# Score matmuls of the small levels, split over the two column halves of the TensorE array

## The chip, the cores and the metric

The kernel runs on one core of a Trainium2 chip. The metric is the device time of one execution in microseconds (us); lower is better. The trace used below is of one profiled execution of the kernel before the change.

## The reference, cut to what matters

The computation is a gated linear attention over 4 batches of 8 heads (768 tokens, head size 48), followed by a mixture of four experts and by a second feed-forward layer. The change touches the attention alone.

```python
f = 1.0 / (1.0 + np.exp(-f_logit))
for t in range(S):
    state = f[:, :, t, :, None] * state + np.einsum('bhd,bhe->bhde', k[:, :, t], v[:, :, t])
    y[:, :, t] = np.einsum('bhd,bhde->bhe', q[:, :, t], state)
...
for e in range(E):                      # x: 3072 tokens x 384
    h = np.maximum(x @ w1[e], 0.0)
    out += p[:, e:e + 1] * (h @ w2[e])
...
h = (x @ w1) * (x @ w2) @ w3            # second layer
return h @ w_out
```

## The kernel before, in words

**Attention in levels.** The 768 tokens of a head are cut into 6 chunks of 128. Two heads are worked on together, a pair: 48 rows of the first head at partitions 0 to 47, 48 of the second at 64 to 111, so that operands have 112 partitions. There are 16 pairs, 4 for each batch. Inside a chunk the decay between a query and a key is built up in seven levels, with blocks of 1, 2, 4, 8, 16, 32 and 64 tokens (`LEVELS`). At a level of block size s the chunk is cut into blocks of 2s tokens; queries in the right half of a block meet keys in the left half of the same block. TensorE makes the products, VectorE (DVE) multiplies queries and keys with the decays of this level (L819, L821) for the next one, and picks the wanted entries out of the products by a mask into `scores` (L840). GpSimd (POOL) makes the next level's decays (L978).

**The score matmul of a level (L564).** For each of the 6 chunks there is one full fp32 matmul: the stationary operand is the chunk's keys (112 partitions x 128 columns), the moving operand the right-half queries of both heads (112 x 128), the result 128 keys x 128 queries in PSUM. A level takes two PSUM banks, three chunks in each (`ring`, three banks; while the first batch is worked on also the two `hps` banks). Each fp32 matmul of the program stands in the trace as two weight loads (PEld) and two matmuls (PE), so that a level is 12 and 12 records. Of a result only the blocks on the diagonal are read. For block sizes up to 32 a block of 2s tokens lies within one half of the chunk, so that the products of keys of one half with queries of the other are masked out.

**Order of the work.** Each engine runs one list of instructions in the order of `plan`, which `schedule` writes. First comes the attention of batch 0, two pairs interleaved, together with the product `w34` of two weight matrices (L454 to L456, `acc<-w_half`). From some 150 us on the experts run, in steps of 9 matmuls into `hps` (stage `first`, x times weights) and 9 into `acc` (stage `second`), of 384 moving columns each and in fp32r. After each step the plan takes one step of the next batch's attention: one level, or the transposes of the keys (L575), the state update (L586) or the outputs (L602, L606). So TensorE has one level between two stretches of 18 wide matmuls. The attention of the last batch is over near 1050 us, after which only expert and feed-forward steps are left.

**Waits.** A level's matmuls wait for the decayed queries and keys (`qk_scaled`) and for the bank's earlier user; `level_done` then releases L819 on DVE. At the start DVE clears `f_sb`, `qqk_sb` and the two `scores` tiles (L784 to L788), and then waits for the loads of the first pair.

Of the kernel before, what the change touches and what calls it, by code (L numbers as in the profile page):

```python
# [12 lines left out]
P = 128  # L13
LEVELS = [1, 2, 4, 8, 16, 32, 64]
NL = len(LEVELS)
HALF = P // 2
# [216 lines left out]
def build(nc, qT, kT, fT, q_nat, k_nat, v_nat, probs, w1, w2, m2w1, m2w2, w3T, w_out, masks_in, ident_in, own_head_in, outT):  # L233
# [5 lines left out]
    ROWS = 64 + D  # L239
# [4 lines left out]
    HC = CH // 2  # L244
# [14 lines left out]
    with ExitStack() as ctx:  # L259
# [7 lines left out]
        def signal(name, events, step=1):  # L267
            return Signal(nc, ctx, name, events, step)

        def flat(t):  # L270
            return t[:, :, :].rearrange("p a b -> p (a b)")
# [32 lines left out]
        hps = [ctx.enter_context(nc.psum_tensor(f"hps{i}", [P, 512], F32)) for i in range(2)]  # L304
        ring = [ctx.enter_context(nc.psum_tensor(f"ring{i}", [P, 512], F32)) for i in range(NR)]
# [3 lines left out]
        def slot_of(n):  # L309
            return n if n < 3 else (n - 3) % 2  # L310
# [10 lines left out]
        bank_of, bank_user_before, hps_user = {}, {}, {}  # L321
# [67 lines left out]

        probe_set = signal("probe_set", [()])  # L390
        heads_zeroed = [signal(f"heads_zeroed{i}", [()]) for i in range(3)]
        scores_zeroed = signal("scores_zeroed", [(0,), (1,)])
        qk_scaled = signal("qk_scaled", [(n, 1 if stage == "qk_scale" else 2 * LEVELS[rest[0]])
                                         for stage, args in plan if stage in ("qk_scale", "level")
# [41 lines left out]
        def wait_bank(eng, use):  # L436

            before = bank_user_before[use] if use in bank_user_before else use
            if before is None:
                return  # L440
            kind, *args = before
            if kind == "level":
                eng.wait_ge(selected.sem, selected.at(*args))
            elif kind == "k_turn":
                eng.wait_ge(kT_copied.sem, kT_copied.at(*args))
            elif kind == "update":
                eng.wait_ge(state_done.sem, state_done.at(args[0], 0))
            elif kind == "y":
                eng.wait_ge(y_added.sem, y_added.at(*args))
            else:  # L450
                eng.wait_ge(x_lo_made.sem, x_lo_made.at(*args))

        def products(eng, bank, l_hi, l_lo, r_hi, r_lo, start, stop):
            eng.matmul(bank, l_hi, r_hi, start=start, stop=False)  # L454
            eng.matmul(bank, l_hi, r_lo, start=False, stop=False)  # L455
            return eng.matmul(bank, l_lo, r_hi, start=False, stop=stop)  # L456
# [91 lines left out]
        def tensor_program(pe):  # L548
            for stage, args in plan:
                if stage == "level":  # L550
                    n, li = args
                    size, slot = LEVELS[li], slot_of(n)
                    QQK = slots[slot][0]
                    K = QQK[:, 2, :]
                    pe.wait_ge(qk_scaled.sem, qk_scaled.at(n, size))
                    if li == 0:
                        pe.wait_ge(k_loaded[slot].sem, k_loaded[slot].at(n, 1))
                    for t in range(2):
                        wait_bank(pe, ("level", n, li, t))
                    right = QQK[0:ROWS, 0:2, :].rearrange("p t (c m two i) -> p t c m two i", c=CH, two=2, i=size)  # L560
                    for c in range(CH):
                        j = c % HC
                        out = bank_of["level", n, li, c // HC][:, j * P:(j + 1) * P].rearrange("p (t m i) -> p t m i", t=2, i=size)
                        mm = pe.matmul(out, K[0:ROWS, c * P:(c + 1) * P], right[:, :, c, :, 1, :], start=True, stop=True)  # L564
                    mm.then_inc(level_done.sem, 1)
                elif stage == "k_turn":
                    n, = args
                    K = slots[slot_of(n)][0][:, 2, :]
# [9 lines left out]
                elif stage == "update":  # L578
                    n, = args
# [5 lines left out]
                    for c in range(CH - 1):  # L585
                        mm = pe.matmul(bank_of["update", n][0:ROWS, c * UD:(c + 1) * UD], kT_sb[n % 2][:, c, :],  # L586
                                       vy_sb[:, c, hp * UD:(hp + 1) * UD], start=True, stop=True)
                    mm.then_inc(update_done.sem, 1)
                elif stage == "y":
                    n, = args  # L590
# [5 lines left out]
                    for t in range(2):  # L596
                        wait_bank(pe, ("y", n, t))
                        bank = bank_of["y", n, t]
                        for j in range(HC):
                            c = t * HC + j  # L600
                            if c:
                                pe.matmul(bank[:, j * UD:(j + 1) * UD], q_b[0:ROWS, c - 1, :], state[0:ROWS, c - 1, :],  # L602
                                          start=True, stop=False)
                            for a in range(2):
                                vc = slice((2 * hp + a) * D, (2 * hp + a + 1) * D)
                                mm = pe.matmul(bank[:, (2 * j + a) * D:(2 * j + a + 1) * D], sc[:, c, a, :], vy_sb[:, c, vc],  # L606
                                               start=c == 0, stop=c == 0 or a == 1)
# [9 lines left out]
                elif stage == "w34_product":  # L617
                    ft, part = args
                    (wo_hi, wo_lo), (w3_hi, w3_lo) = wr
                    bank = acc[ft % KT][:, 0:DM]  # L620
# [4 lines left out]
                    for k in range(part * FT // 2, (part + 1) * FT // 2):  # L625
                        lc, rc = ft % 3 * F + k * P, k * DM
                        mm = products(pe, bank, w3_hi[:, lc:lc + P], w3_lo[:, lc:lc + P],
                                      wo_hi[:, rc:rc + DM], wo_lo[:, rc:rc + DM], k == 0, k == FT - 1)
                    if part:
                        mm.then_inc(w34_done.sem, 1)  # L630
                elif stage == "first":
                    t, = args
                    b, g, tb, ft = steps[t]
                    half, fl = divmod(ft, FH)
                    hi, lo = wr[half]
                    xh, xl, cols = (x_hi, x_lo, slice(tb * TB, (tb + 1) * TB)) if g < E else (x2_hi, x2_lo, slice(0, TB))
                    for which in range(1 if g < E else 2):
# [16 lines left out]
                        for k in range(KT):  # L654
                            if ft == 0 and g == 0:
                                pe.wait_ge(x_lo_made.sem, x_lo_made.at(b, k, tb))
                            if ft == 0 and g == E and which == 0:
                                pe.wait_ge(x2_lo_made.sem, x2_lo_made.at(b, tb, k))
                            wc = which * W_A + k * FH * P + fl * P
                            mm = products(pe, hps[bank_no][:, 0:TB], hi[:, wc:wc + P], lo[:, wc:wc + P],  # L660
                                          xh[:, k, cols], xl[:, k, cols], k == 0, k == KT - 1)
# [4 lines left out]
                elif stage == "second":  # L666
                    t, = args
                    b, g, tb, ft = steps[t]
                    half, fl = divmod(ft, FH)
# [4 lines left out]
                    for m in range(KT):  # L674
# [14 lines left out]
                        mm = products(pe, acc[m][:, 0:TB], w_hi, w_lo, hi[:, :], lo[:, :], ft == 0, ft == FT - 1)  # L689
# [91 lines left out]
        def vector_program(dve):  # L781
            for stage, args in plan:
                if stage == "begin":
                    dve.memset(table_probe[:, :], 0.0).then_inc(probe_set.sem, 1)  # L784
                    dve.memset(f_sb[0][:, :], 0.0)
                    dve.memset(flat(qqk_sb[0]), 0.0).then_inc(heads_zeroed[0].sem, 1)
                    for i in range(2):
                        dve.memset(scores[i][:, :, :, :], 0.0).then_inc(scores_zeroed.sem, 1)  # L788
                elif stage == "diag_sum":
                    b, c = args  # L790
# [5 lines left out]
                elif stage == "qk_scale":  # L796
                    n, = args
# [8 lines left out]
                elif stage == "level":  # L806
                    n, li = args
# [4 lines left out]
                    m = S // (2 * hb)  # L812
                    v = QQK[0:ROWS, :, :].rearrange("p t (m two i) -> p t m two i", two=2, i=hb)
                    ends = f[0:ROWS, :].rearrange("p (m two i) -> p m two i", two=2, i=hb)[:, :, :, hb - 1:hb]
                    left, right = ends[:, :, 0, :], ends[:, :, 1, :]
# [18 lines left out]
                    for t in range(2):  # L834
                        if li:
                            dve.wait_ge(selected.sem, selected.at(n, li - 1, t))
                        out = scores[n % 2][:, t * HC:(t + 1) * HC, :, :].rearrange(
                            "p c a (m two i) -> p (c a) m two i", two=2, i=hb)[:, :, :, 1, :]
                        data = bank_of["level", n, li, t][:, 0:HC * P].rearrange("p (c m i) -> p c m i", c=2 * HC, m=mb)
                        dve.copy_predicated(out, mask, data).then_inc(selected.sem, 1)  # L840
                elif stage == "update":
                    n, = args
# [16 lines left out]
                elif stage == "y":  # L859
                    n, = args  # L860
# [47 lines left out]
                elif stage == "activate" and steps[args[0]][1] == E:  # L908
                    t, = args
# [6 lines left out]
                elif stage == "h_low":  # L916
                    t, = args
# [14 lines left out]
                elif stage == "second" and steps[args[0]][3] == FT - 1:  # L932
                    b, g, tb, _ = steps[args[0]]
                    cols = slice(tb * TB, (tb + 1) * TB)
                    for m in range(KT):
                        xa, bank = x2_acc[:, m, cols], acc[m][:, 0:TB]
# [88 lines left out]
        @block.vector  # L1025
        def _(eng):
            vector_program(eng)

        @block.tensor
        def _(eng):  # L1030
            tensor_program(eng)
# [28 lines left out]
```

## Time and profile before

| what | value |
|---|---|
| median of 3 runs (lowest, highest) | 1470.7 us (1470.59, 1471.96) |
| the profiled execution's own time | 1470.88 us |
| its span in the trace | 1469.1 us |
| busy PE / PEld / DVE / ACT / POOL | 96% / 95% / 48% / 25% / 34% |
| mean granted clock of TensorE | 0.994 of full speed |

The profiled execution took 1.8 us more than its span, and its time is within 0.2 us of the median. The busy time of PE is a union over matmuls that are pipelined and whose ends are modelled: the mean time of one matmul is longer than the distance from one start to the next, and that distance is what a matmul costs in a stream. On merged lines of the timeline the number behind the start is the length of the whole group, "x12" its count.

### The profile page before, as it was taken

How to read it: one execution, taken by the hardware profiler on the slowest of the kernel's cores; microseconds unless marked ns; L12 is line 12 of the kernel's file. 1: busy time of each engine (PE TensorE's matmuls, PEld its weight loads, DVE VectorE, ACT ScalarE, POOL GpSimd, SP SyncE). 2: the span in 40 equal slices, each digit the busy share in tenths (PEclk: the TensorE clock that was granted, in tenths of full speed). 3: DMA queues.
4: the chain of work that ended last, by engine and by line, in shares of the span. 5: the costliest groups of instructions: out<-in, count | busy, mean ns of one | idle time of the engine just before them, and what ended most of it. 6: DMA issues, size and time to landing. Idle time of an engine off the chain costs nothing.

```text
span 1469.1 us, 21294 instructions
## 1 busy us (share of the span) xinstructions
PE 1413.9 (96%) x8728; PEld 1397.6 (95%) x8728; DVE 706.6 (48%) x1185; ACT 365.5 (25%) x662; POOL 496.1 (34%) x420
## 2 busy tenths in 40 slices
PE   4988899999999999999999999999999999999998
PEld 4888899999999999999999999999999999999998
DVE  7987665764323467556223276567323222222222
ACT  1121222122232312131333312221223233223321
POOL 2312334353440424262532243343434033244320
PEclk9999899999999999999999999999999999999999
DMA  6431623030211432130311162311112032123100
GB/s 172 130 82 44 196 65 103 22 100 22 76 65 39 145 114 76 46 100 23 97 44 43 39 204 64 91 44 54 44 54 87 17 113 76 44 76 97 43 1 33
DMA packets 68352, 109.65 MB, mean 75 GB/s; under 512 B 5152, under 2 KB 43168, under 8 KB 68256
## 3 DMA queue, kind: packets, MB, share of 16 engines
q1 hardware_dynamic: 68256, 108.30, 24.8%
q8 instruction: 69, 1.13, 0.3%
q14 instruction: 27, 0.22, 0.0%
HBM read 103.51 MB, written 4.77 MB: 74 GB/s over the span
## 4 chain that ended last, share of the span: by engine, by line
PE 80%; DVE 9%; DMA 4%; POOL 2%; issue 2%; ACT 1%; SPq 1%; POOLq 0%; DVEq 0%; ACTq 0%
PE hps L454 12%; PE hps L456 12%; PE hps L455 12%; PE acc L456 10%; PE acc L454 10%; PE acc L455 10%; PE ring L564 7%; DMA kn_sb<-k_nat 4%; PE ring L606 2%; DVE scores L840 2%; DVE qqk_sb L819 2%; DVE qqk_sb L821 2%; PE ring L602 1%; POOL w_half_lo L1002 1%; POOL qn_sb L970 1%
## 5 line engine op out<-in xcount | busy, mean ns | idle before, releaser
L1002 POOL TENSOR_TENSOR w_half_lo<-raw,w_half_hi 128x768 fp32r<-128x768 f32 x156 | 290.1, 1863 | 376.0 <-ACT w_half_hi L736 375.9
L454 PE MATMUL hps<-x_hi,w_half_hi 128*128 128x384 f32 x1152 | 400.7, 348 | 5.6 <-POOL w_half_lo L1002 3.2
L456 PE MATMUL hps<-x_hi,w_half_lo 128*128 128x384 f32 x1152 | 387.7, 337 | 0.0
L455 PE MATMUL hps<-x_lo,w_half_hi 128*128 128x384 f32 x1152 | 387.7, 337 | 0.0
L762 ACT ACTIVATE h_hi<-hps 128x384 fp32r<-128x384 f32 x256 | 126.0, 492 | 746.4 <-PE hps L456 746.4
L921 DVE SCALAR_TENSOR_TENSOR h_lo<-hps,h_hi 128x384 fp32r<-128x384 f32 x256 | 141.8, 556 | 242.3 <-ACT h_hi L762 242.3
L456 PE MATMUL acc<-h_hi,w_half_lo 128*128 128x384 f32 x768 | 256.9, 335 | 0.0
L454 PE MATMUL acc<-h_hi,w_half_hi 128*128 128x384 f32 x768 | 256.5, 334 | 0.0
L455 PE MATMUL acc<-h_lo,w_half_hi 128*128 128x384 f32 x768 | 256.5, 334 | 0.0
L454 PEld LDWEIGHTS hps<-x_hi,w_half_hi 128*128 128x128 f32 x1152 | 218.0, 189 | 9.0 <-issue 7.7
L455 PEld LDWEIGHTS hps<-x_lo,w_half_hi 128*128 128x128 f32 x1152 | 217.9, 189 | 0.0
L456 PEld LDWEIGHTS hps<-x_hi,w_half_lo 128*128 128x128 f32 x1152 | 217.4, 189 | 0.0
L564 PE MATMUL ring<-qqk_sb 112*128 112x128 f32 x1164 | 161.4, 290 | 34.6 <-DVE qqk_sb L803 16.5
L564 PEld LDWEIGHTS ring<-qqk_sb 112*128 112x128 f32 x1164 | 153.2, 203 | 42.3 <-DVE qqk_sb L803 17.4
L819 DVE TENSOR_TENSOR qqk_sb<-qqk_sb,f_sb 112x768 f32<-112x768 f32 x105 | 111.7, 1064 | 97.4 <-PE ring L564 96.0
L456 PEld LDWEIGHTS acc<-h_hi,w_half_lo 128*128 128x128 f32 x768 | 144.2, 188 | 0.0
L454 PEld LDWEIGHTS acc<-h_hi,w_half_hi 128*128 128x128 f32 x768 | 144.1, 188 | 0.0
L455 PEld LDWEIGHTS acc<-h_lo,w_half_hi 128*128 128x128 f32 x768 | 144.1, 188 | 0.0
L736 ACT CAST w_half_hi<-raw 128x768 fp32r<-128x768 f32 x160 | 132.1, 828 | 0.8 <-DMA raw<-w 0.8
L915 DVE TENSOR_TENSOR h_f<-hps,a_sb 128x384 f32<-128x384 f32 x64 | 35.7, 558 | 196.1 <-PE hps L456 172.4
L840 DVE COPY_PREDICATED scores<-masks,ring 128x384 f32<-128x384 int32 x202 | 130.0, 706 | 0.0
L1009 POOL TENSOR_TENSOR x_acc<-weighted,x_acc 128x384 f32<-128x384 f32 x72 | 78.9, 1123 | 134.0 <-DVE weighted L957 134.0
(99 smaller groups left out, 1300.2 us busy)
## 6 DMA issues: line engine op xcount, KB each, us to landing
raw<-w SPq DMA_DIRECT2D x64, 768.0 KB, 4.5
raw<-m2w SPq DMA_DIRECT2D x16, 768.0 KB, 4.4
p_bc<-probs_dram SPq DMA_DIRECT2D x16, 384.0 KB, 3.7
vy_sb<-v_nat SPq DMA_DIRECT2D x4, 1152.0 KB, 10.1
qn_sb<-q_nat SPq DMA_DIRECT2D x24, 192.0 KB, 2.4
kn_sb<-k_nat SPq DMA_DIRECT2D x24, 192.0 KB, 2.6
outT<-x_acc SPq DMA_DIRECT2D x8, 576.0 KB, 3.5
f_sb<-fT SPq DMA_DIRECT2D x30, 144.0 KB, 3.0
```

The source lines that it names most:

```text
L454: eng.matmul(bank, l_hi, r_hi, start=start, stop=False)
L455: eng.matmul(bank, l_hi, r_lo, start=False, stop=False)
L456: return eng.matmul(bank, l_lo, r_hi, start=False, stop=stop)
L564: mm = pe.matmul(out, K[0:ROWS, c * P:(c + 1) * P], right[:, :, c, :, 1, :], start=True, stop=True)
L736: act.copy(wr[half][0][:, cols], raw[:, cols]).then_inc(w_hi_made.sem, 1)
L762: act.activation(h_hi[:, :], hps[t % 2][:, 0:TB], ACT.Relu).then_inc(h_hi_made.sem, 1)
L819: dve.tensor_tensor(v[:, 0:2, :, 1, :], v[:, 0:2, :, 1, :], left.unsqueeze(1).to_broadcast([ROWS, 2, m, hb]), ALU.mult)
L840: dve.copy_predicated(out, mask, data).then_inc(selected.sem, 1)
L915: dve.tensor_tensor(hf, hps[1][:, 0:TB], a, ALU.mult).then_inc(ab_done.sem, 1)
L921: dve.scalar_tensor_tensor(lo[:, :], hps[t % 2][:, 0:TB], 0.0, hi[:, :].bitcast(F32), ALU.max, ALU.subtract).then_inc(h_lo_made.sem, 1)
L1002: pool.tensor_tensor(lo[:, cols], raw[:, cols], hi[:, cols].bitcast(F32), ALU.subtract).then_inc(w_lo_made.sem, 1)
L1009: pool.tensor_tensor(xa, weighted[:, m, :], xa, ALU.add).then_inc(summed.sem, 1)
```

## The change

For the six levels with blocks below 64 each of the 6 score matmuls becomes two. The first has the chunk's first 64 keys as stationary columns and only the queries of the blocks in this half as moving columns (2 heads x 32 = 64); its result goes to PSUM partitions 0 to 63. The second does the same for the other half, to partitions 64 to 127. In the built program the two have a tile of 128 rows x 64 columns of the array, at column 0 and column 64; every other matmul keeps the full 128 x 128 tile. The level of 64 is left as it is. As the masked-out parts of a bank are no longer written before the first reads, DVE clears the five banks once at the start, and TensorE's first level waits for that as well.

```diff
+        banks_zeroed = signal("banks_zeroed", [()])
...
                     if li == 0:
                         pe.wait_ge(k_loaded[slot].sem, k_loaded[slot].at(n, 1))
+                        if n == 0:
+                            pe.wait_ge(banks_zeroed.sem, 1)
...
                     for c in range(CH):
                         j = c % HC
-                        out = bank_of["level", n, li, c // HC][:, j * P:(j + 1) * P].rearrange("p (t m i) -> p t m i", t=2, i=size)
-                        mm = pe.matmul(out, K[0:ROWS, c * P:(c + 1) * P], right[:, :, c, :, 1, :], start=True, stop=True)
+                        bank = bank_of["level", n, li, c // HC]
+                        if size == HALF:
+                            out = bank[:, j * P:(j + 1) * P].rearrange("p (t m i) -> p t m i", t=2, i=size)
+                            mm = pe.matmul(out, K[0:ROWS, c * P:(c + 1) * P], right[:, :, c, :, 1, :], start=True, stop=True)
+                            continue
+
+
+                        blocks = HALF // size // 2
+                        for half in range(2):
+                            rows, ms = slice(half * HALF, (half + 1) * HALF), slice(half * blocks, (half + 1) * blocks)
+                            out = bank[rows, j * P:(j + 1) * P].rearrange("p (t m i) -> p t m i", t=2, i=size)[:, :, ms, :]
+                            keys = K[0:ROWS, c * P + half * HALF:c * P + (half + 1) * HALF]
+                            mm = pe.matmul(out, keys, right[:, :, c, ms, 1, :], start=True, stop=True)
                     mm.then_inc(level_done.sem, 1)
...
                     dve.memset(flat(qqk_sb[0]), 0.0).then_inc(heads_zeroed[0].sem, 1)
+                    for bank in ring + hps:
+                        ins = dve.memset(bank[:, 0:HC * P], 0.0)
+                    ins.then_inc(banks_zeroed.sem, 1)
                     for i in range(2):
                         dve.memset(scores[i][:, :, :, :], 0.0).then_inc(scores_zeroed.sem, 1)
```

In TensorE's list a level of an expert step stands between the wide matmuls of `acc` and of `hps`. Before:

```order
L455 MATMUL acc<-h_lo,w_half_hi 128x384
L456 MATMUL acc<-h_hi,w_half_lo 128x384
L564 MATMUL ring<-qqk_sb 128x128 x6
L454 MATMUL hps<-x_hi,w_half_hi 128x384
L455 MATMUL hps<-x_lo,w_half_hi 128x384
```

The same place now, where line numbers have moved (L564 is now L569 for the level of 64 and L578 for the others):

```order
L456 MATMUL acc<-h_lo,w_half_hi 128x384
L457 MATMUL acc<-h_hi,w_half_lo 128x384
L578 MATMUL ring<-qqk_sb 64x2x32 x12
L455 MATMUL hps<-x_hi,w_half_hi 128x384
L456 MATMUL hps<-x_lo,w_half_hi 128x384
```

Six full matmuls have become twelve half ones, and the array's tile changes ahead of them and behind them. Counted over the program, the 1152 half matmuls form 85 such stretches with 169 changes of the tile: 72 stretches of 12 in the attention of batches 1 to 3, and 13 in batch 0 (the first of 108, three of 24, nine of 12).

On DVE the start of the list is now this; the two L802 rows are new, and stand ahead of the clearing of `scores` and of the first work on queries:

```order
L800 MEMSET qqk_sb 128x2304
L802 MEMSET ring 128x384 x3
L802 MEMSET hps 128x384 x2
L805 MEMSET scores 128x1536 x2
L820 TENSOR_TENSOR qqk_sb<-qqk_sb,f_sb 112x1536
L836 TENSOR_TENSOR qqk_sb<-qqk_sb,f_sb 112x768
```

Nothing else moved on DVE, and the other engines' lists are the same.

## Rows read from the trace of the kernel before

**Rows 1.** Page: busy time by engine; granted clock in 40 slices of the span.
```profile
PE 1413.9 (96%) x8728; PEld 1397.6 (95%) x8728; DVE 706.6 (48%) x1185; ACT 365.5 (25%) x662; POOL 496.1 (34%) x420
...
PEclk9999899999999999999999999999999999999999
```

**Rows 2.** Busy time of each engine in stretches of the span, with granted clock.
```profile
200.00:400.00 200.00, 197.40 (x1289) 196.71 (x1288) 105.64 (x177) 44.78 (x80) 78.82 (x70) 1.00 0.23 67
400.00:800.00 400.00, 394.68 (x2451) 390.99 (x2450) 187.65 (x320) 107.31 (x197) 143.36 (x118) 1.00 0.24 73
800.00:1050.00 250.00, 245.47 (x1594) 243.25 (x1593) 143.31 (x238) 56.39 (x104) 87.32 (x80) 1.00 0.24 73
```

**Rows 3.** The same for L564 alone: PE and PEld, busy time (records).
```profile
12.40:45.00 32.60, 24.92 (x103) 22.68 (x104) 1.00 0.67 186
...
150.00:200.00 50.00, 12.26 (x84) 11.28 (x84) 0.91 0.52 160
200.00:400.00 200.00, 31.81 (x252) 31.12 (x252) 1.00 0.23 67
400.00:800.00 400.00, 43.82 (x336) 42.18 (x336) 1.00 0.24 73
800.00:1050.00 250.00, 42.74 (x336) 41.19 (x336) 1.00 0.24 73
```

**Rows 4.** Timeline of PE around one level; start, length.
```profile
506.65 0.33 PE L456 MATMUL acc<-h_hi,w_half_lo 128*128 128x384 f32 x1
...
507.17 0.34 PE L456 MATMUL acc<-h_hi,w_half_lo 128*128 128x384 f32 x1
507.35 1.52 PE L564 MATMUL ring<-qqk_sb 112*128 112x128 f32 x12
508.62 0.42 PE L454 MATMUL hps<-x_hi,w_half_hi 128*128 128x384 f32 x1
508.88 0.34 PE L455 MATMUL hps<-x_lo,w_half_hi 128*128 128x384 f32 x1
```

**Rows 5.** Timeline of PEld at the same level.
```profile
507.17 1.50 PEld L564 LDWEIGHTS ring<-qqk_sb 112*128 112x128 f32 x12
```

**Rows 6.** Timeline of PE: outputs and state update, 128 and 112 stationary columns.
```profile
540.03 1.13 PE L586 MATMUL ring<-vy_sb,kT 128*112 128x96 f32 x10
...
544.56 0.43 PE L602 MATMUL ring<-state,q_both 112*128 112x96 f32 x2
544.82 0.57 PE L606 MATMUL ring<-vy_sb,scores 128*128 128x48 f32 x4
545.23 0.43 PE L602 MATMUL ring<-state,q_both 112*128 112x96 f32 x2
```

**Rows 7.** Groups by line and shape: busy, mean ns of one, idle before.
```profile
L564 PE MATMUL ring<-qqk_sb 112*128 112x128 f32 x1164 | 161.4, 290 | 34.6 <-DVE qqk_sb L803 16.5 <-DVE scores L840 14.2 <-DVE qqk_sb L821 3.9
...
L586 PE MATMUL ring<-vy_sb,kT 128*112 128x96 f32 x160 | 18.3, 261 | 1.3 <-ACT kT L712 1.3
```

**Rows 8.** L564 of `ring`: duration ns, least/median/most.
```profile
L564 PEld LDWEIGHTS ring<-qqk_sb x1164: 186/192/338, 12.4 to 1030.0; 112*128 112x128 f32 x194
L564 PE MATMUL ring<-qqk_sb x1164: 272/275/583, 12.4 to 1030.1; 112*128 112x128 f32 x194
```

**Rows 9.** Timeline of PE: a level that had to wait for its data.
```profile
502.73 1.63 PE L564 MATMUL ring<-qqk_sb 112*128 112x128 f32 x12 [0.16 <-DVE qqk_sb L803]
```

**Rows 10.** Timeline of the start, DVE and PE.
```profile
1.00 0.70 DVE L785 MEMSET f_sb<- 128x768 f32 x1
...
5.98 1.34 DVE L788 MEMSET scores<- 128x1536 f32 x1 [0.27 <-issue]
...
10.63 1.76 DVE L803 TENSOR_TENSOR qqk_sb<-qqk_sb,f_sb 112x1536 f32<-112x1536 f32 x1 [3.32 <-DMA qqk_sb<-kT]
...
12.45 2.93 PE L564 MATMUL ring<-qqk_sb 112*128 112x128 f32 x12 [12.45 <-DVE qqk_sb L803]
```

**Rows 11.** Chain that ended last, 0 to 185 us, by line.
```profile
by line: DVE scores L840 10.5%; PE ring L564 8.3%; issue 7.1%; DVE qqk_sb L819 6.3%; DVE qqk_sb L821 6.0%; DMA kn_sb<-k_nat 5.9%; DVE qqk_sb L803 4.2%; PE hps L564 3.5%; DVE x_acc L819 3.4%; PE acc L454 3.4%; PE acc L456 3.3%; PE acc L455 3
```

## Prediction

> **What bounds the kernel now.** I read the page first: PE is busy 96% of the span, PEld 95%, everything else under half, and the granted clock is full but for one slice [rows 1]. A share over the whole span hides stages, so I then cut it: from 200 us on PE is busy 98 to 99% in each stretch, at full clock, with DVE at about half [rows 2]. There TensorE's own list is the path to the end, and a microsecond less on it is a microsecond less in all. The attention of batches 1 to 3 runs between 150 and 1050 us; its levels are 84 + 252 + 336 + 336 = 1008 records, twelve to a level, so 84 levels [rows 3], of which 6 in 7, 72, are changed. The other 24 changed levels are in batch 0, before 150 us. There the chain is mixed: of 0 to 185 us it gives L564 only 8.3% + 3.5%, some 22 us, and DVE's score and decay lines more [rows 11].
>
> **What a level costs now.** In the middle of the run a level stands between two streams of wide matmuls. From the wide matmul at 507.17 to the one at 508.88 pass 1.71 us, of which two wide ones at their regular distance of 0.173 (506.65 to 507.17 are three such) are not the level's: 1.36 us for the level [rows 4]. Its 12 matmuls take 1.52 us with the pipelined end of the last: (1.52 - 0.275) / 11 = 0.113 us from start to start, with 0.275 the median length of one [rows 4, 8]. The 12 weight loads take 1.50 us over the same stretch, each beside the matmul ahead of it [rows 5].
>
> Which of the two sets the pace? The outputs tell: six records, four with 48 moving columns and two with 96, take 0.67 us from 544.56 to 545.23, 0.112 each, as much as a level's with 128 moving columns; all have 128 stationary columns [rows 6]. The state update with 112 stationary columns paces at (1.13 - 0.261) / 9 = 0.097 us [rows 6, 7]. So the weight load sets the pace where the moving side is short, and goes by stationary columns. For a level the two are about equal, as the full moving side of 128 columns also fits in 0.113.
>
> **The change, step by step.**
>
> *Twice the records, each half as large.* A level becomes 24 loads and 24 matmuls. A load of 64 columns is, by the rows at 112 and 128 columns, between 0.052 us (continuing their slope of 0.015 us for 16 columns) and 0.056 (half of 0.112); the moving side also halves. The trace has no load of 64 columns; no row shows a pace under 0.097, which is the far upper bound of one. I take 0.056, the proportional one.
>
> *Do the two halves run side by side?* No row shows it, since every matmul here uses the whole array. If they don't, 24 x 0.056 = 1.34 us: nothing is gained, because the two halves together load the same 128 columns. If they do, each fp32 matmul's two records follow each other on their own half, but its second goes beside the other half's first, so a level is about 13 x 0.056 = 0.73 us, 0.63 less. The far bound below is zero gain, the far bound above 0.68. I take the overlap, for each half has columns of its own to be loaded and streamed into, and its own PSUM partitions; that is a choice, and the largest doubt here.
>
> *The change of the tile, twice a level.* Before, the stream runs through: the level's first load starts with the wide matmul ahead of it at 507.17, and the level's first matmul follows 0.18 us behind that one [rows 4, 5]. After it, the next stretch's weights may not be loaded under the old tile's last matmul. Low bound: nothing, if they can. If just the loads come out in the open: a level that waited for data took 1.63 us instead of 1.52, which prices an open load of 128 columns at 0.11 [rows 4, 9], one of 64 at half of it, together 0.165. If also each tail has to run out, 0.275 - 0.112 = 0.163 is added on both sides: 0.49 [rows 8]. If the load's own lead time (median 0.192 against its pace of 0.112 [rows 8]) shows as well, 0.65. I take 0.33, midway between open loads alone and open loads with both tails.
>
> The Trainium skill, TensorEngine Tiling (Array Packing), Key Properties, says that changing the tiling mode drains the engine. By that rule both tails run out, 0.49 us a level, and the sum below would be 72 x 0.14 = 10 us in place of 22; no run here shows it yet.
>
> *Sum for 150 to 1050 us:* 72 x (0.63 - 0.33) = 21.6 us less.
>
> *Batch 0.* The first levels are on the chain and slow: twelve records take 2.93 us [rows 10], so half of one is worth over a microsecond. Three such come one after the other, then DVE leads the chain. Of the 22 us of L564 on the chain, 4 are of batch 1 and a seventh is the level of 64, which leaves 15; halved that is 7.5, and 12 of the 13 stretches, paying 0.33 with perhaps half of them on the chain, give back 2. I take 5 us less; zero if the halves don't overlap.
>
> *Clearing five banks.* A clear of 768 columns takes 0.70 us, one of 1536 1.34 [rows 10]: 384 columns are about 0.36 us, five of them 1.8, or at worst five times 0.70 = 3.5. DVE is through at 7.32 and waits 3.32 us for the load of the first pair's keys [rows 10]: the clears lie in that wait, and so cost nothing; without the cover they would cost 1.8. At 3.5 us the excess is 0.2. TensorE's new wait is over by then, as its first level starts at 12.45 behind L803; all of TensorE's list is queued behind that wait, but none of it could start sooner.
>
> *Elsewhere.* The masks, L840 and the level of 64 do the same work; the expert steps' ACT, DVE and POOL have slack, so a shorter level makes no other engine late: DVE's share of 200 to 400 us, 53% [rows 2], rises by about one point.
>
> Sum: 21.6 + 5 = 26.6 us off the profiled execution's 1470.88, of which 1469.1 is span; it equals the median 1470.7 within 0.2. That gives 1444 us.
>
> **Rivals.**
>
> *The halves go one after the other.* For it: loads set the pace now [rows 6], and the columns loaded are as many as before; if loads have one path into the array, the whole gain is gone. Against it: only that nothing in the trace forces one path. Then each of the 72 levels pays just its tile changes, 72 x 0.33 = 24 us, and batch 0 some 2: 1497 us, and 1484 to 1510 for 0.165 to 0.49 a level. Slower. It decides as soon as the overlap saves less than the tile changes cost.
>
> *Overlap, but the changes of the tile eat it.* At 0.63 us a level the two are equal; that takes both tails and nearly the loads' whole lead time. Time: 1468 to 1472.
>
> *The loads no longer hide under matmuls in the half tile.* Now twelve loads and twelve matmuls share one stretch [rows 4, 5], though both use the same 112 rows; that speaks against it. If each of the 24 loads came ahead of its matmul, a level would be 24 x (0.056 + 0.053) = 2.6 us: 72 x (1.26 + 0.33) = 114 us more, 1585 or over. The Trainium skill, TensorE: Matmul & The Clock Gate, Part 3, says that loads overlap matmuls in flight only when the row group differs; the two halves have the same one. The trace disagrees for the full array, as just said, so I give it little.
>
> **How the numbers follow.** Overlap with moderate tile changes 0.55; one after the other 0.30; overlap eaten 0.08; loads in the open, or anything between it and the second, 0.07. The prediction is the first: 1444 us, its own range 1426 (0.165 a level) to 1462. With the second case the range is 1426 to 1512. A measurement of this kernel can tell about 0.2%, 3 us, from no change: faster 0.55, within 0.2% 0.08, slower 0.37.
>
> **What would show it.** In the changed profile a level's 24 matmuls should take about 0.9 us on the timeline, with starts that come in twos (a second record of one half with the first of the other) and 12 x 0.056 between first and last; a stretch of 1.34 means one after the other. The gap between the last wide matmul and the level, and between the level and the next wide one, gives the price of the tile changes: together 0.33 beyond the present spacing, and PE should show idle time of about that at L454 and at the level. DVE's clears should lie before 10.63 us and L803 start when it does now. From 1050 us on nothing should differ. The prediction is wrong if the loads of the two halves follow each other, if a half load is not half as long, or if the tile changes cost over 0.6 us a level.

## The result, and the profile after

The changed kernel takes 1448.24 us (median of 4 runs, 1446.24 to 1450.06) against 1470.64 us before: a ratio of 0.9846, 95% interval 0.9829 to 0.9863. The forecast was 1444. A second set of runs gave 1449.2 us and 0.9845 (0.9826 to 0.9864). The profiled execution has a span of 1445.0 us, 24.1 less than before.

The page of the changed kernel, to be held against [rows 1]: PE has 1152 matmul records more, and was busy 44 us less.

```profile
PE 1369.8 (95%) x9880; PEld 1332.8 (92%) x9880; DVE 719.0 (50%) x1190; ACT 365.4 (25%) x662; POOL 496.4 (34%) x420
...
PEclk9999999999999999999999999999999999999999
```

Now the half matmuls alone in three stretches, as in [rows 3] (PE and PEld, busy time and records). In the second, 576 records are 24 levels, 0.92 us of busy time each; before, 336 were 28 levels, 1.56 each.

```profile
200.00:400.00 200.00, 16.55 (x432) 14.15 (x432) 1.00 0.21 63
400.00:800.00 400.00, 22.08 (x576) 18.93 (x576) 1.00 0.24 74
800.00:1050.00 250.00, 22.08 (x576) 18.96 (x576) 1.00 0.27 82
```

One level on PE's timeline, the counterpart of [rows 4]:

```profile
598.93 0.34 PE L457 MATMUL acc<-h_hi,w_half_lo 128*128 128x384 f32 x1
599.20 0.92 PE L578 MATMUL ring<-qqk_sb 112*64 112x64 f32 x24
600.04 0.44 PE L455 MATMUL hps<-x_hi,w_half_hi 128*128 128x384 f32 x1
600.33 0.34 PE L456 MATMUL hps<-x_lo,w_half_hi 128*128 128x384 f32 x1
```

From 598.93 to 600.33 pass 1.40 us, which is also the median of the 72 levels; without two wide matmuls of 0.173 a level is 1.05 us, where it was 1.36. And the same level on PEld, to be held against [rows 5]:

```profile
598.76 0.19 PEld L457 LDWEIGHTS acc<-h_hi,w_half_lo 128*128 128x128 f32 x1
599.20 0.78 PEld L578 LDWEIGHTS ring<-qqk_sb 112*64 112x64 f32 x24 [0.25 <-issue]
600.04 0.19 PEld L455 LDWEIGHTS hps<-x_hi,w_half_hi 128*128 128x128 f32 x1
```

Before, the level's first load started together with the last wide matmul. Now PEld stands idle for 0.25 us ahead of the level, and the first half load waits until 0.27 us after that matmul's start. The durations (ns, least/median/most) are these; each half load is 0.054 us shorter than a full one [rows 8]:

```profile
L578 PEld LDWEIGHTS ring<-qqk_sb x2004: 132/138/232, 12.1 to 1001.4; 112*64 112x64 f32 x183
L578 PE MATMUL ring<-qqk_sb x2004: 217/222/369, 12.1 to 1001.4; 112*64 112x64 f32 x183
```

So the mean distance between starts is (0.92 - 0.222) / 23 = 0.030 us, where a half load by itself was estimated at 0.056. Single records show how that comes about. These are views of the same level cut off after 599.24 us (PEld) and 599.41 us (PE):

```profile
599.20 0.14 PEld L578 LDWEIGHTS ring<-qqk_sb 112*64 112x64 f32 x2 [0.25 <-issue]
```
```profile
599.20 0.39 PE L578 MATMUL ring<-qqk_sb 112*64 112x64 f32 x6
```

Loads and matmuls start in twos, 0.007 us apart, and one two follows the other after 0.058 us: 12 twos take the 0.70 us.

Where did the 24 us go? The first expert matmul of the kernel before, and under it that of the changed one:

```profile
148.20 0.66 PE L454 MATMUL hps<-x_hi,w_half_hi 128*128 128x384 f32 x1 [1.81 <-issue]
```
```profile
143.89 0.66 PE L455 MATMUL hps<-x_hi,w_half_hi 128*128 128x384 f32 x1 [2.16 <-issue]
```

Up to there the split of batch 0 gave 4.3 us. In the second profile of the same kernel this matmul starts at 146.28, so that it gave 1.9 there; the granted clock from 80 to 120 us was 0.88 on average in that execution, 0.96 in the first and 1.00 before the change. Whether the clock makes the whole difference is not shown. The last score matmul started at 1030.1 [rows 8] and now starts at 1006.1 (its row):

```profile
L569 PE MATMUL ring<-qqk_sb x162: 272/275/348, 66.0 to 1006.1; 112*128 112x128 f32 x162
```

That makes 24.0 us up to there, 19.7 of them in the attention of batches 1 to 3 (19.4 in the second profile). From then to the end both take 439 us.

At the start DVE's clears stand where DVE waited before:

```profile
4.18 1.19 DVE L802 MEMSET ring<- 128x384 f32 x3
5.41 0.79 DVE L802 MEMSET hps<- 128x384 f32 x2
...
8.11 1.34 DVE L805 MEMSET scores<- 128x1536 f32 x1 [0.27 <-issue]
10.27 1.76 DVE L820 TENSOR_TENSOR qqk_sb<-qqk_sb,f_sb 112x1536 f32<-112x1536 f32 x1 [0.83 <-DMA qqk_sb<-kT]
```

The two groups take 2.0 us, DVE still waits 0.83 for the load, and the first work on queries starts at 10.27 (10.63 before).

### The profile page after: what moved, and what is told of

The parts are those of the page before. It is cut to its first block, busy times and chain, and to the rows that moved or that the text cites. A ratio compares the mean times of both kernels' runs of the same rounds, so it can differ in the third digit from the quotient of the medians.

```text
span 1445.0 us, 23603 instructions
## 1 busy us (share of the span) xinstructions
PE 1369.8 (95%) x9880; PEld 1332.8 (92%) x9880; DVE 719.0 (50%) x1190; ACT 365.4 (25%) x662; POOL 496.4 (34%) x420
## 4 chain that ended last, share of the span: by engine, by line
PE 76%; DVE 9%; DMA 5%; POOL 5%; issue 2%; SPq 2%; ACT 1%; POOLq 0%; DVEq 0%; ACTq 0%
PE hps L455 13%; PE hps L457 12%; PE hps L456 12%; PE acc L455 10%; PE acc L457 10%; PE acc L456 10%; DMA kn_sb<-k_nat 5%; PE ring L578 2%; PE ring L620 2%; DVE scores L857 2%; POOL w_half_lo L1019 2%; DVE qqk_sb L836 2%; PE ring L616 1%; POOL qn_sb L987 1%; DVE qqk_sb L838 1%
## 5 line engine op out<-in xcount | busy, mean ns | idle before, releaser
L455 PEld LDWEIGHTS hps<-x_hi,w_half_hi 128*128 128x128 f32 x1152 | 217.1, 188 | 17.5 <-issue 7.9
L836 DVE TENSOR_TENSOR qqk_sb<-qqk_sb,f_sb 112x768 f32<-112x768 f32 x105 | 124.3, 1184 | 62.7 <-PE ring L578 48.1
L578 PEld LDWEIGHTS ring<-qqk_sb 112*64 112x64 f32 x2004 | 70.5, 144 | 64.1 <-issue 29.4
L578 PE MATMUL ring<-qqk_sb 112*64 112x64 f32 x2004 | 82.2, 233 | 43.6 <-DVE scores L857 23.1
## 6 DMA issues: line engine op xcount, KB each, us to landing
vy_sb<-v_nat SPq DMA_DIRECT2D x4, 1152.0 KB, 10.7
```

The costliest lines, as they stand in the source:

```text
L578: mm = pe.matmul(out, keys, right[:, :, c, ms, 1, :], start=True, stop=True)
L836: dve.tensor_tensor(v[:, 0:2, :, 1, :], v[:, 0:2, :, 1, :], left.unsqueeze(1).to_broadcast([ROWS, 2, m, hb]), ALU.mult)
```

## The experiments

The theory: the two column halves load and stream side by side, a change of the tile costs about 0.33 us for two, and the rest is arithmetic. Its first rival: the halves take turns.

**The same matmuls, grouped by half.** Only the order within a level changes.

```diff
-                    for c in range(CH):
+                    halves_of = [(c, half) for half in range(2) for c in range(CH)] if size < HALF else [(c, 0) for c in range(CH)]
+                    for c, half in halves_of:
...
-                        for half in range(2):
```

> The same half matmuls in another order: in each changed level the six of the first half first, then the six of the second, so that neighbours stand on the same column half. Theory (the gain is two halves working side by side): neighbours on one half can't overlap, a pair of records costs 0.056 us again, a level's 24 starts span about 1.3 us instead of 0.70; 72 levels x 0.6 = 43 us and some 5 in batch 0 more than the changed kernel's 1448: about 1496, slower than before the change. Rival (a half-wide fp32 matmul is simply cheap, 0.030 us wherever it stands): 1448, no difference.

Measured: 1479.54 us, 1.0055 of before (1.0036 to 1.0074), slower. A level of it on PE's timeline:

```profile
565.46 0.34 PE L457 MATMUL acc<-h_hi,w_half_lo 128*128 128x384 f32 x1
565.73 1.43 PE L577 MATMUL ring<-qqk_sb 112*64 112x64 f32 x24
...
567.37 0.34 PE L456 MATMUL hps<-x_lo,w_half_hi 128*128 128x384 f32 x1
```

The mean distance is (1.43 - 0.222) / 23 = 0.0525 us, against 0.030 for the same instructions in the other order. The start of this level, cut off after 565.92 us:

```profile
565.73 0.39 PE L577 MATMUL ring<-qqk_sb 112*64 112x64 f32 x3
```

Three records in the 0.39 us in which the changed kernel has six: on one half they start singly, 0.058 us apart. (The mean is a little lower because records of the two halves stand side by side for a moment where the second six begin.) So the gain is the neighbourhood of the two halves, and a half matmul alone isn't cheap. This is the kernel that the rival described; a level costs 1.91 - 0.346 = 1.56 us, more than a full one. The time rose by 31 us and not by the 48 expected: 72 x 0.51 is 37, of which 28 show between the first expert matmul and the last level, because PE waited less for DVE (below).

**A change of the tile, priced.** In both runs each changed level has one chunk as a full matmul (two full records in place of four half ones), in the first the last chunk, in the second the third.

```diff
-                        if size == HALF:
+                        if size == HALF or c == 5:
```
```diff
-                        if size == HALF:
+                        if size == HALF or c == 2:
```

> In each changed level the sixth chunk is one full matmul again, the other five stay split; two changes of the tile a level as now. Ten half records fewer than twenty-four would be four: 4 x 0.030 = 0.12 us go, 2 x 0.113 = 0.226 come, 0.10 a level, 72 x 0.10 = 7.6 us and about 1 in batch 0: 1457. It is the base for the next run; both theories on the price of a change of the tile say the same here.

> As the run before, but the third chunk is the full one, so that a level has four changes of the tile instead of two and the same matmuls. Theory (a change of the tile costs by itself, 0.31 us for two): 72 x 0.31 = 22 us more than the run before, some 2 in batch 0: about 1480, and slower than before the change. Rival (the price belongs to the neighbouring wide matmuls or to a level's first load, not to the tile): the same time as the run before, 1457.

Measured: 1457.92 us (0.9901, 0.9884 to 0.9917), as expected, and 1473.45 (1.0028, 1.0008 to 1.0048; ten runs from 1470.42 to 1482.12), between theory and rival. A level of the first, then of the second:

```profile
561.93 0.34 PE L457 MATMUL acc<-h_hi,w_half_lo 128*128 128x384 f32 x1
562.20 0.80 PE L578 MATMUL ring<-qqk_sb 112*64 112x64 f32 x20
562.93 0.49 PE L569 MATMUL ring<-qqk_sb 112*128 112x128 f32 x2
...
563.44 0.34 PE L456 MATMUL hps<-x_lo,w_half_hi 128*128 128x384 f32 x1
```
```profile
568.36 0.34 PE L457 MATMUL acc<-h_hi,w_half_lo 128*128 128x384 f32 x1
568.63 0.45 PE L578 MATMUL ring<-qqk_sb 112*64 112x64 f32 x8
569.01 0.49 PE L569 MATMUL ring<-qqk_sb 112*128 112x128 f32 x2
569.43 0.57 PE L578 MATMUL ring<-qqk_sb 112*64 112x64 f32 x12
...
570.21 0.34 PE L456 MATMUL hps<-x_lo,w_half_hi 128*128 128x384 f32 x1
```

From wide to wide 1.51 and 1.85 us: two more changes of the tile, with the same matmuls, cost 0.34, so the rival (the price belongs to the wide matmuls or to a level's first load) falls. The kernel's time rose by 15.5 us, not by 72 x 0.34 = 24; again PE waited less (below).

**All queries in each half matmul.** The loads stay halved, the streams are full.

```diff
-                            out = bank[rows, j * P:(j + 1) * P].rearrange("p (t m i) -> p t m i", t=2, i=size)[:, :, ms, :]
+                            out = bank[rows, j * P:(j + 1) * P].rearrange("p (t m i) -> p t m i", t=2, i=size)
...
-                            mm = pe.matmul(out, keys, right[:, :, c, ms, 1, :], start=True, stop=True)
+                            mm = pe.matmul(out, keys, right[:, :, c, :, 1, :], start=True, stop=True)
```

> The half matmuls with all 128 queries as moving columns instead of the 64 that are needed: loads as in the changed kernel, streams twice as long. Theory (loads and streams of the two halves both overlap): each record's stream is 0.107, two at a time, a level's starts span 13 x 0.112 = 1.4 instead of 0.70: 72 x 0.7 = 50 us more than 1448 and some 5 in batch 0, about 1503. Rival (only the loads overlap, the streams take turns): 24 x 0.107 = 2.6 a level, 72 x 1.9 = 137 more, 1585 or over. Second rival (the streams don't count, loads set the pace): 1448.

Measured: 1485.71 us, 1.0093 (1.0077 to 1.0108), nearer to the 1503 of the theory than to either rival. A level, and its start cut off after 575.3 us:

```profile
575.06 1.53 PE L578 MATMUL ring<-qqk_sb 112*64 112x128 f32 x24
```
```profile
575.06 0.44 PE L578 MATMUL ring<-qqk_sb 112*64 112x128 f32 x4
```

With a median length of 0.273 a record, the mean distance is (1.53 - 0.273) / 23 = 0.0547 us. That mean alone would also fit streams that take turns, at 0.055 us each: the wide matmuls pass 384 columns in 0.173 us, which for 128 is 0.058. The single records decide: here too they start in twos, 0.007 us apart, and the twos follow each other after 0.109 us, so the second stream doesn't wait for the first. Nor would the quarters (below) fit streams in turn, with 32 columns every 0.009 us where the wide matmuls' pace makes it 0.014. As the loads of the changed kernel start in twos as well, and the grouped run shows 0.058 us for load and matmul on one half, loads and streams of the two halves both overlap. The time that was expected, 1503, took PE's waits as they were; they fell here too (below).

**The split without batch 0.**

```diff
-                        if size == HALF:
+                        if size == HALF or n < PAIRS:
```

> The split in the attention of batches 1 to 3 alone; batch 0 has full matmuls as before the change, and the clears of the five banks and TensorE's wait for them are gone. Theory (batch 0 gives 4.3 us of the 24, the clears cost nothing): first expert matmul at 148.2 us as before the change, about 1452. Rival (the clears do cost): first expert matmul earlier than 148.2 by up to 2 us. Second rival (batch 0's gain is lost again in waits): 1448.

Measured: 1452.65 us, 0.9873 (0.9856 to 0.989); the run of the changed kernel beside it:

> The changed kernel once more, on the same chip as the next three: 1446 to 1450.

It gave 1449.2, so batch 0 is worth 3.5 us by the medians. The first expert matmul of the run without the split in batch 0:

```profile
148.54 0.41 PE L454 MATMUL hps<-x_hi,w_half_hi 128*128 128x384 f32 x1 [2.16 <-issue]
```

That is 0.3 us from the kernel before. Up to there the two kernels are the same, neither having clears, so this run can't tell what the clears cost. What speaks for nothing is the 0.83 us that DVE still waits behind them for its load, in the rows of the start above.

**Column quarters.** For blocks up to 16 a chunk has four separate quarters.

```diff
+                        parts = 4 if size <= 16 else 2
+                        wide, blocks = P // parts, HALF // size // parts
...
-                        for half in range(2):
+                        for part in range(parts):
...
```

> For the five levels up to 16, four matmuls of 32 stationary and 32 moving columns on the four column quarters instead of two on the halves; the level of 32 stays on halves. Theory (tiles work side by side, so the price goes with columns over tiles): 48 pairs of records in about 0.36 us a level instead of 0.70, 60 levels x 0.34 = 20 us less than 1448, about 1428. Rival (records can't start closer than the 0.030 us seen now): 48 x 0.030 = 1.44 us a level, 60 x 0.73 = 44 us more, about 1492.

Measured: 1440.39 us, 0.9795 (0.9775 to 0.9816), faster than both kernels, but 12 us short of the theory's 1428. A level of 48 records:

```profile
602.62 0.34 PE L457 MATMUL acc<-h_hi,w_half_lo 128*128 128x384 f32 x1
602.88 0.63 PE L579 MATMUL ring<-qqk_sb 112*32 112x32 f32 x48
...
603.72 0.34 PE L456 MATMUL hps<-x_lo,w_half_hi 128*128 128x384 f32 x1
```

The mean distance is (0.63 - 0.196) / 47 = 0.009 us, and a level 1.10 - 0.346 = 0.75 against 1.05 on halves. Sixty levels should give 18 us; the kernel got 8 to 9. What took the rest? PE's waits (engine, line, waited for: us, times, longest), here of the changed kernel from 150 to 1060 us, then of the quarters:

```profile
PE ring L578 <- DVE scores L857: 14.0, 15, 2.7
PE ring L578 <- DVE qqk_sb L820: 4.3, 3, 4.0
PE hps L455 <- DVE h_lo L938: 2.9, 11, 0.3
```
```profile
PE ring L579 <- DVE scores L858: 15.1, 19, 1.6
PE hps L455 <- DVE h_lo L939: 8.1, 19, 0.6
```

In the grouped run the wait for the score copies was 8.6 us in 5 places in the same stretch, in the kernel before 10.7 in 11. The shorter a level, the more often DVE comes last.

The traces say how much. Take the time from the first expert matmul to the last score matmul, and sort the distances from one wide matmul to the next by what stands between them. If each took the median of its sort, the time would be that of the third column; the last column is the rest, which is waits and stretches at a lower granted clock (us).

| kernel | measured | at medians | rest |
|---|---|---|---|
| before | 881.9 | 855.2 | 26.7 |
| changed | 862.2 | 832.9 | 29.3 |
| grouped by half | 890.3 | 869.9 | 20.4 |
| last chunk full | 872.0 | 840.3 | 31.7 |
| third chunk full | 884.0 | 863.3 | 20.7 |
| all queries | 894.8 | 877.3 | 17.5 |
| quarters | 853.3 | 815.1 | 38.1 |

At medians the runs do what a level's price says: 22 us less for the change, 37 more for the grouping, 23 more for two changes of the tile, 18 less on quarters. The rest goes the other way, by up to 12 us, and most of that stands at the levels themselves.

**One bank instead of two.** The level's results are packed, 64 columns a chunk, and DVE picks them by partition half.

```diff
-                            out = bank[rows, j * P:(j + 1) * P].rearrange("p (t m i) -> p t m i", t=2, i=size)[:, :, ms, :]
+                            out = bank[rows, c * HALF:(c + 1) * HALF].rearrange("p (t m i) -> p t m i", t=2, i=size)
```

> The two half results of the six chunks are packed into one PSUM bank (64 columns a chunk) instead of two, and DVE picks the entries by partition half instead of by bank; the clears are gone. TensorE's waits for L857 (23 us in all in the changed profile) are waits for a bank. Theory (the bank is what is late): a level that now waits for L857 starts as soon as its data are there, about 1 us earlier at some ten places, 1438 or so. Rival (DVE's own work is late, the bank only its last sign): the wait goes over to L838 and the time stays 1446 to 1450.

Measured: 1462.33 us, 0.9939 (0.9921 to 0.9958), 13 us slower than the changed kernel. Theory and rival both fell on the time. The longest of its waits over the whole span:

```profile
PE hps L457 <- DVE h_lo L944: 19.6, 25, 1.6
PE ring L577 <- DVE qqk_sb L816: 18.6, 5, 12.2
PE ring L577 <- DVE qqk_sb L834: 17.6, 15, 3.2
```

PE no longer waits for a bank, but for the decayed keys, and 19.6 us for `h_lo` where the changed kernel had 2.9. DVE is what is late. Its two copies of a level and the instruction behind them, the packed kernel first, then the changed one:

```profile
566.66 1.17 DVE L858 COPY_PREDICATED scores<-masks,ring 64x384 f32<-64x384 int32 x2
567.86 0.56 DVE L944 SCALAR_TENSOR_TENSOR h_lo<-hps,h_hi 128x384 fp32r<-128x384 f32 x1
```
```profile
558.76 1.04 DVE L857 COPY_PREDICATED scores<-masks,ring 128x384 f32<-128x384 int32 x2
559.69 0.55 DVE L938 SCALAR_TENSOR_TENSOR h_lo<-hps,h_hi 128x384 fp32r<-128x384 f32 x1
```

A single copy takes as long as before (medians 0.585 and 0.579 us) and has as many columns, but the changed kernel's DVE starts the next instruction before a copy has ended, and the packed one doesn't: from the first copy to the instruction behind the second pass 0.93 us there and 1.20 here. That is 0.27 us in each of 96 levels, 26 us of DVE time; the kernel lost 13. Most of the loss came early: the first expert matmul starts at 153.05, 7 to 9 us later than in the two profiles of the changed kernel. Why the packed copies don't overlap was not tested.

**A second pair of tiles for the diagonal loads.** At a batch's start DVE stands at L811 behind POOL, and POOL behind a load. Two of the second layer's tiles serve as the second pair.

```diff
-            if c:
-                add("diag_load", b, c)
+            if c + 1 < CH:
+                add("diag_load", b, c + 1)
...
+        qn_sb, kn_sb = [qn_one[:, :], a_sb[:, 0, :]], [kn_one[:, :], a_sb[:, 1, :]]
```

> The changed kernel with a second pair of tiles for the loads of the diagonal products (L987, L811), so that the next chunk's loads run while this one is worked on. Theory (part of the gain is given back at the start of each batch's attention, where DVE stands at L811 for POOL and POOL for that load, and the next level comes late): the long levels near 168, 506 to 516 and 845 to 854 us go, some 6 us over three batches and perhaps 3 in batch 0: about 1440. Rival (DVE is late there in any case): 1446 to 1450 as the changed kernel.

> Column quarters for the levels up to 16 together with the second pair of tiles. Theory (the quarters' own gain of 0.29 us a level, 17.6 us, was half given back in such waits): more gain from the second tiles than on halves, 9 to 12 us below the 1440 of the quarters alone, about 1430. Rival (the waits that ate it are others, DVE's work beside POOL's): 1436 to 1440.

Measured: 1446.36 us (0.9827, 0.9811 to 0.9843) on halves and 1438.65 (0.9779, 0.976 to 0.9799) on quarters, the fastest kernel here; the ranges of both overlap with those of the runs without. The rivals hold for the most part. On halves batch 0 did get shorter, more than the theory said: the first expert matmul starts at 140.06, 4 to 6 us earlier than in the two profiles of the changed kernel. But from there to the last score matmul it took 865.7 us instead of 862.2, and 3.5 were lost again. One place where that can be seen, DVE and POOL at the start of a batch:

```profile
500.11 1.82 POOL L1022 TENSOR_TENSOR w_half_lo<-raw,w_half_hi 128x768 fp32r<-128x768 f32 x1
...
500.26 3.44 DVE L839 TENSOR_TENSOR qqk_sb<-qqk_sb,f_sb 112x768 f32<-112x768 f32 x1
...
501.89 0.99 POOL L990 TENSOR_TENSOR a_sb<-a_sb 128x384 f32<-128x384 f32 x1
```

DVE's work on the queries, with a median of 0.96 us in the kernel before, takes 3.44 beside two POOL instructions (the second works on the new tiles). Here the earlier load only brought POOL's work beside DVE's; whether that is the whole of the 3.5 us was not taken apart.

## Why the prediction was right, point by point

**What bounds the kernel.** Right: from 150 to 1050 us a shorter level shortened the kernel, and nothing after 1050 moved.

**Two halves side by side.** This was the step with the largest doubt. Right, and shown: 0.030 us between starts on alternating halves, in twos that are 0.058 apart, against 0.058 for each record on one half. A level's stream is 24 x 0.030 = 0.73 us, as forecast, 0.63 less than before. The rule of the Trainium skill, TensorE: Matmul & The Clock Gate, Part 3, on loads and row groups, does not hold here: both halves use the same 112 rows, and the 24 loads of a level, 0.78 us on the timeline, lie beside its 24 matmuls, 0.92. The rival with loads in the open, 2.6 us a level, is ruled out by the same rows. (No row had its 0.053 for a half stream; the run with all queries, at 0.109 for 128 columns, makes it 0.055.)

**The change of the tile.** Taken at 0.33 midway between 0.165 and 0.49; measured 0.34 by the pair of runs, and 0.32 in the changed kernel itself (1.05 less the 0.73). The drain that the Trainium skill, TensorEngine Tiling (Array Packing), Key Properties, states agrees in kind: PEld idles 0.25 us ahead of the level. Running out both tails as well as opening both loads, 0.49, was too much: on the level above, the first load under the new tile starts 0.07 us before the last matmul under the old one ends, by the profile's modelled ends, on either side. The sign that PE would stand idle did not come, only PEld does. How a change divides into tail and load was not separated. Taking the middle of two bounds was a choice and not a working, so that it fits this closely is partly luck.

**The sum.** 72 x 0.31 = 22 us by the rows above, forecast 21.6; the stage gave 19.7. The term that was missing is 2.6 us of waits that came back (26.7 to 29.3 in the table): the forecast said that no other engine gets late, and DVE did, at a few levels (PE's wait for the score copies rose from 10.7 to 14.0 us). Small here, it took half of the gain on quarters. The range was wider below than its own working: 0.165 a level gives 72 x 0.465 + 5 = 38.5 us less, which is 1432 and not 1426. The result lies inside either.

**Batch 0 and the clears.** Forecast 5 and 0; measured 4.3 and 1.9 in two profiles and 3.5 by the medians, and for the clears 0, as far as DVE's wait behind them shows. The 5 was a rough estimate, and these three don't pin it down.

The 4 us between the forecast and the median are, by the first profile, 2 in the stage, 1 in batch 0, and 1.4 by which the median lies above the profiled execution's 1446.87.

## What to carry to other kernels

Where a product is needed only in diagonal blocks, cut the matmul by output partitions and let neighbours in program order stand on different column tiles: here the pace then went nearly by columns over tiles (0.113, 0.030 and 0.009 us), and the same instructions sorted by tile gave the gain back. Weigh it against the changes of the tile: a chunk here saved 0.105 us (0.63 over six) and two changes cost 0.34, so that by estimate a stretch of three chunks would have gained nothing. As PE's share shrinks, look for which engine ends its waits next before paying for the next cut.

## What the runs showed of the hardware that was not expected

Four column quarters overlap almost as well as two halves: a mean of 0.009 us from one record's start to the next, fp32, 32 stationary and 32 moving columns, against 0.030 on halves and 0.113 on the whole array.

DVE's products for the decays, which read two operands from SBUF, took up to four times as long where POOL was at work. In the changed kernel, with POOL's line of a view that ends before its next instruction:

```profile
300.87 2.56 POOL L1019 TENSOR_TENSOR w_half_lo<-raw,w_half_hi 128x768 fp32r<-128x768 f32 x1
...
301.65 2.20 DVE L838 TENSOR_TENSOR qqk_sb<-qqk_sb,f_sb 112x384 f32<-112x384 f32 x1
```

The same instruction has a median of 0.55 us in the kernel before. The Trainium skill, SBUF — State Buffer, SBUF: two separate sides, says of the port pair that DVE and GpSimd share that whoever starts first holds it for its whole instruction; L838, started at 301.65 while POOL was at work, ends at 303.85, 0.42 us after POOL's instruction does at 303.43, and the trace agrees as far as one such place can show.
